# The order of work at attention's entry, its state carry on VectorE, and routing's gates after its row numbers

### Which function is being tuned?

```python
# B, H, S, D = 4, 8, 768, 48; 3072 tokens of 384; 8 experts of width 1024; feed-forward width 2048
mag = np.sqrt(a_re * a_re + a_im * a_im)
scale = np.minimum(mag, 0.999) / (mag + 1e-06)
a_re_n, a_im_n = (a_re * scale, a_im * scale)
for t in range(S):                       # complex state with decay, per head
    new_re = ar * S_re - ai * S_im
    new_im = ar * S_im + ai * S_re
    S_re, S_im = (new_re + kv, new_im)   # kv = outer(k[t], v[t])
    y[:, :, t] = q[:, :, t] @ S_re
# routing and experts, on x = y as tokens
do_compute = x @ w_skip > 0
e_idx = argmax(xc @ w_gate);  gate_w = softmax(xc @ w_gate)[e_idx]
out[do_compute] = xc + gate_w * (relu(xc @ w1[e]) @ w2[e])
# feed-forward
h = x @ w_in;  g = h * np.tanh(sp)       # sp = softplus(h)
return g @ w_out
```

### Which lines change?

In attention, `carry` moves from GpSimd's list into VectorE's; in steps 2 and 3 the evacuations of the turned tiles come ahead of the table load and logarithms of ScalarE, and `log_norm(3)` and `log_re(4)` later; VectorE's wraps, `log_ratio` and `carry_on` change places; TensorE's `carry_turn` moves from the beginning or end of a step to its middle.

In routing, only the token numbers go into the first one-hot table (before: numbers and the gates as a high and a low part); the gates get a table, 24 matmuls and a turn of their own, after the row numbers. Constant tables are prepared by GpSimd, and some small operations of VectorE are merged. VectorE waits with `low_part` until GpSimd has issued the gathers. The numbers of TensorE's `keep_busy` matmuls change, and nine are added behind the first turn of the experts.

```diff
-                    carry(2)
...
                 elif n == 2:
                     result(1)
                     angle(3)
+                    evacuate_three(3)
                     act.preload_act_table_set(LOG_EXP)
                     log_tan(3)
-                    evacuate_three(3)
-                    log_norm(3)
                     evacuate_last(3)
                     columns(2)
+                    log_norm(3)
                 elif n == 3:
-                    log_re(4)
                     result(2)
                     evacuate_three(4)
+                    log_re(4)
                     decays(s)
                     evacuate_last(4)
...
@@ -558,6 +540,19 @@
...
+            def carry(w):
+                rows = LEN[w] - no_carry(w)
+                dve.wait_ge(ge_in, ge_count(w + 1))
+                if w > 1:
+                    dve.wait_ge(g_tr, w - 1)
+                dve.tensor_tensor(g_mid[0:rows], g_rows[0:rows, 0], g_rows[0:rows, 1], ALU.mult).then_inc(g_prod, 1)
+                dve.wait_ge(g_exp, w)
+                dve.wait_ge(g_prod, w)
+                for part in range(2):
+                    op = dve.tensor_tensor(g_both[0:rows, :, part], heads_of(g_mid[0:rows]), heads_of(g_rows[0:rows, 2]),
+                                           ALU.mult)
+                op.then_inc(g_pre, 1)
...
                     wrap(4)
                     add_kv(0)
+                    carry(1)
                     rotate_q(2)
                     wrap(5)
                     log_ratio(2)
...
                 elif n == 2:
                     mask(2)
                     add_kv(2)
+                    wrap(s)
                     rotate_q(4)
                     log_mag(3)
-                    wrap(s)
                     wrap(s + 1)
-                    log_ratio(3)
-                    carry_on(2)
+                    carry(2)
                 elif k == 0:
                     mask(n)
                     if w < NU:
                         log_mag(w)
                         wrap(s + 1)
-                    advance(n)
+                    if n % NC < CK:
+                        add_kv(n)
                     rotate_q(n + 2)
                     if w < NU:
                         wrap(s + 2)
+                    if n % NC < CK:
+                        carry_on(n)
+                    if w < NU:
                         log_ratio(w)
                 elif k == 1:
                     mask(n)
+                    if n == 3:
+                        carry_on(2)
+                        wrap(s + 2)
+                        log_ratio(3)
                     if w + 1 < NU:
                         tangent(w + 1)
                     advance(n)
-                    if n == 3:
-                        wrap(s + 2)
                     rotate_q(n + 2)
                     if w < NU:
                         highest(w)
@@ -704,9 +705,11 @@
                     mask(n)
                     advance(n)
                     rotate_q(n + 2)
+                    if w < NU:
+                        carry(w)
                     if w + 1 < NU:
+                        wrap(START[w + 1])
                         lowest(w + 1)
-                        wrap(START[w + 1])
...
-                if k == 0 and n > 2 and w - 1 < NU:
-                    pe.wait_ge(state_ok, kv_index(n))
-                    carry_turn(w - 1)
...
                 elif n == 3:
+                    turn(4, range(3))
                     angle_sums(s + 2)
+                    pe.wait_ge(kv_read, 3)
+                    carry_turn(2)
...
-                if more:
+                if more and n != 3:
...
+                if k == 0 and n > 2 and w - 1 < NU:
+                    pe.wait_ge(kv_read, kv_index(n) + (c < CK))
+                    carry_turn(w - 1)
...
                 mm.then_inc(y_sum, 1)
-                if n == 2:
-                    pe.wait_ge(kv_read, 3)
-                    carry_turn(2)
...
+            pool.wait_ge(iotas, 5)
+            pool.tensor_copy(number_f[:, :, 0], number[:]).then_inc(tables, 1)
+            pool.tensor_copy(iota_ef[:], iota_e[:]).then_inc(tables, 1)
+            pool.memset(allone[:], 1.0).then_inc(tables, 1)
+            pool.memset(cum[:, 0:1], 0.0).then_inc(tables, 1)
+            pool.memset(off[:, E_N], float(2 * TL * TILE)).then_inc(tables, 1)
+            pool.memset(first[:, 0:1], 0.0).then_inc(tables, 1)
...
-            pool.memset(slots_T, 0.0).then_inc(ids_padded, 1)
...
+            pool.memset(mark[:], 0.0).then_inc(begun, 1)
...
-            keep_busy(25)
-            pe.wait_ge(in_tile_ok, 3)
+            keep_busy(14)
+            pe.wait_ge(in_tile_ok, 1)
             for j in range(NT):
                 if j % (NT // SLOT_PARTS) == 0:
                     pe.wait_ge(slot_ok, j // (NT // SLOT_PARTS) + 1)
-                mm = pe.matmul(ps[0:3 * MAX_TILES, 7, 0:TILE], in_tile[:, j], in_slot[:, j], start=(j == 0), stop=(j == NT - 1))
+                mm = pe.matmul(ps[0:MAX_TILES, 7, 0:TILE], in_tile[:, j], in_slot[:, j], start=(j == 0), stop=(j == NT - 1))
             mm.then_inc(by_slot, 1)
             pe.wait_ge(slots_copied, 1)
-            pe.transpose(ps[0:TILE, 6, 0:P], slots_T, ident[:]).then_inc(by_tile, 1)
-            keep_busy(24)
+            pe.transpose(ps[0:TILE, 6, 0:MAX_TILES], slots_T, ident[0:MAX_TILES, 0:MAX_TILES]).then_inc(by_tile, 1)
+            keep_busy(10)
+            pe.wait_ge(gate_ok, 1)
+            for j in range(NT):
+                mm = pe.matmul(ps[0:MAX_TILES, 5, 0:TILE], gate_tile[:, j], in_slot[:, j].bitcast(F32), start=(j == 0), stop=(j == NT - 1))
+            mm.then_inc(by_gate, 1)
+            keep_busy(4)
+            pe.wait_ge(slots_copied, 2)
+            pe.transpose(ps[0:TILE, 4, 0:MAX_TILES], gates_T, ident[0:MAX_TILES, 0:MAX_TILES]).then_inc(by_gate, 1)
+            keep_busy(8)
...
-            dve.memset(allone[:], 1.0)
-            dve.tensor_copy(number_f[:, :, 0], number[:])
-            dve.memset(off[:, E_N], float(2 * TL * TILE))
-            link(dve.tensor_copy(iota_ef[:], iota_e[:]))
-
-            link(dve.tensor_scalar(do[:], lg[:, :, E_N], 0.0, None, ALU.is_gt))
+            dve.wait_ge(tables, 6)
             dve.wait_ge(diff_ok, 1)
-            link(dve.tensor_scalar(eq, diff, 0.0, None, ALU.is_equal))
-
-            link(dve.scalar_tensor_tensor(eq, eq, -float(E_N), iota_ef[:], ALU.mult, ALU.add))
+            link(dve.scalar_tensor_tensor(eq, diff, 0.0, iota_ef[:], ALU.is_equal, ALU.mult))
             link(dve.tensor_reduce(emin[:], eq, AX.X, ALU.min))
-            link(dve.tensor_tensor(emin[:], emin[:], do[:], ALU.mult))
-            link(dve.tensor_scalar(cls[:, 0], emin[:], float(E_N), None, ALU.add))
+            link(dve.scalar_tensor_tensor(cls[:, 0], lg[:, :, E_N], 0.0, emin[:], ALU.is_gt, ALU.mult))
             dve.tensor_tensor(hot[:], iota_c[:], cls[:].broadcast_to([P, NE1, NT]), ALU.is_equal).then_inc(hot_ok, 1)
...
-            link(dve.tensor_copy(gw_hi[:], gw[:]))
-            link(dve.tensor_tensor(gw_lo[:], gw[:], gw_hi[:].bitcast(F32), ALU.subtract))
 
             dve.wait_ge(counts, 1)
-            link(dve.tensor_copy(tot[:], ps[:, 5, 0:NE1 * NT]))
-            link(dve.tensor_tensor_scan(cum[:], allone[:], tot[:], 0.0, ALU.mult, ALU.add))
-            link(dve.tensor_tensor(cum[:], cum[:], tot[:], ALU.subtract))
-            dve.tensor_tensor(pos[:].rearrange("p e t -> p (e t)"), ps[:, 4, 0:NE1 * NT], cum[:], ALU.add)
-
-            link(dve.tensor_copy(base[:, :, 0], cum[:].rearrange("p (e t) -> p e t", e=NE1)[:, :, 0]))
-            link(dve.tensor_tensor(ntile[:], base[:, 1:NE1, 0], base[:, 0:E_N, 0], ALU.subtract))
+            link(dve.tensor_tensor_scan(cum[:, 1:NE1 * NT + 1], allone[:], ps[:, 5, 0:NE1 * NT], 0.0, ALU.mult, ALU.add))
+            ahead = cum[:, 0:NE1 * NT]
+            base = ahead.rearrange("p (e t) -> p e t", e=NE1)[:, :, 0]
+            dve.tensor_tensor(pos[:].rearrange("p e t -> p (e t)"), ps[:, 4, 0:NE1 * NT], ahead, ALU.add)
+
+            link(dve.tensor_tensor(ntile[:], base[:, 1:NE1], base[:, 0:E_N], ALU.subtract))
             link(dve.tensor_scalar(ntile[:], ntile[:], 1.0 / PAIR, (TILE - 0.5) / PAIR, ALU.mult, ALU.add))
             link(dve.tensor_scalar(ntile[:], ntile[:], MAGIC, MAGIC, ALU.add, ALU.subtract))
             link(dve.tensor_scalar(ntile[:], ntile[:], 1.0, None, ALU.max))
-            dve.memset(first[:, 0:1], 0.0)
             link(dve.tensor_tensor_scan(first[:, 1:E_N + 1], allone[:, 0:E_N], ntile[:], 0.0, ALU.mult, ALU.add))
+            link(dve.scalar_tensor_tensor(off[:, 0:E_N, 0], first[:, 0:E_N], float(PAIR), base[:, 0:E_N],
+                                          ALU.mult, ALU.subtract))
+
+            link(dve.tensor_tensor(pos[:], pos[:], off[:].broadcast_to([P, NE1, NT]), ALU.add))
             dve.tensor_copy(first_i[:], first[0:1]).then_inc(tiles_begun, 1)
```

(49 more changed lines are left out.)

### What did one profiled run look like?

How to read it: one execution, slowest core, us unless ns; L and a number is a source line. 1 busy time by engine, 2 the same in 40 slices (tenths; PEclk the granted TensorE clock), 3 DMA queues, 4 the chain that set the end, 5 groups by cost and what they waited for, 6 DMA issues and landing times. The chain is left out here.

```text
span 894.5 us, 15322 instructions
## 1 busy us (share of the span) xinstructions
PE 845.0 (94%) x5931; PEld 787.5 (88%) x5931; DVE 580.9 (65%) x836; ACT 523.7 (59%) x807; POOL 159.6 (18%) x165
## 2 busy tenths in 40 slices
PE   5779999999998979999998999999999999999998
PEld 4567778777796879999998889999999999999997
DVE  5795898889653867688644665555555555656553
ACT  7785889877643215556425556556555655555554
POOL 2542345335420043323320000000000000000000
PEclk8997999999999989999999999999999999999999
DMA  4431343411316055667531120000001000000000
GB/s 161 139 121 41 107 161 107 133 54 55 110 43 229 3 190 191 251 240 269 197 86 59 54 62 27 27 27 27 27 1 43 12 27 27 27 27 1 27 1 27
DMA packets 27239, 76.50 MB, mean 86 GB/s; under 512 B 3624, under 2 KB 16800, under 8 KB 25120
## 3 DMA queue, kind: packets, MB, share of 16 engines
q1 hardware_dynamic: 24864, 69.33, 22.9%
q0 software_dynamic: 2304, 6.20, 2.2%
HBM read 63.22 MB, written 12.19 MB: 84 GB/s over the span
## 5 line engine op out<-in xcount | busy, mean ns | idle before, releaser
L1776 DVE SCALAR_TENSOR_TENSOR tb<-tb,ps_ffn 128x384 f32<-128x384 f32 x128 | 65.2, 551 | 111.7 <-ACT tb L1725 111.7
L1804 PE MATMUL ps_ffn<-x_hi,w_ffn_hi 128*128 128x384 f32 x384 | 130.0, 339 | 3.8 <-DVE tb L1776 3.7
L1804 PE MATMUL ps_ffn<-w_ffn_hi,g_hi 128*128 128x384 f32 x384 | 131.6, 343 | 1.0 <-DVE g_lo L1784 1.0
L1806 PE MATMUL ps_ffn<-w_ffn_hi,g_lo 128*128 128x384 f32 x384 | 129.5, 337 | 0.0
L1805 PE MATMUL ps_ffn<-w_ffn_lo,g_hi 128*128 128x384 f32 x384 | 129.5, 337 | 0.0
L1805 PE MATMUL ps_ffn<-x_lo,w_ffn_hi 128*128 128x384 f32 x384 | 129.1, 336 | 0.0
L1806 PE MATMUL ps_ffn<-x_hi,w_ffn_lo 128*128 128x384 f32 x384 | 129.0, 336 | 0.0
L1721 ACT ACTIVATE tb<-tb 128x768 f32<-128x768 f32 x64 | 54.2, 846 | 91.8 <-DVE tb L1770 91.8
L1784 DVE TENSOR_TENSOR g_lo<-tb,g_hi 128x768 fp32r<-128x768 f32 x64 | 61.3, 959 | 58.4 <-ACT g_hi L1732 58.4
L1732 ACT ACTIVATE g_hi<-tb 128x768 fp32r<-128x768 f32 x64 | 54.2, 847 | 69.4 <-DVE tb L1776 69.4
L1804 PEld LDWEIGHTS ps_ffn<-x_hi,w_ffn_hi 128*128 128x128 f32 x384 | 72.1, 188 | 6.8 <-DVE tb L1776 5.8
(11 more groups left out here) (225 smaller groups left out, 1854.3 us busy)
## 6 DMA issues: line engine op xcount, KB each, us to landing
w_raw<-w_in SPq DMA_DIRECT2D x16, 1536.0 KB, 6.8
qk<-qk_in SPq DMA_DIRECT2D x24, 384.0 KB, 3.4
v<-v_in SPq DMA_DIRECT2D x24, 192.0 KB, 3.4
x_all<-x_sb SPq DMA_DIRECT2D x4, 1152.0 KB, 4.7
xg<-x_all SPq DMA_DIRECT2D x24, 192.0 KB, 2.6
out<-ob SPq DMA_DIRECT2D x24, 192.0 KB, 1.9
re<-a_re_in SPq DMA_DIRECT2D x7, 576.0 KB, 4.0
im<-a_im_in SPq DMA_DIRECT2D x7, 576.0 KB, 5.0
```

The lines of the kernel that those rows point to most:

```text
L1776: dve.scalar_tensor_tensor(t[:, f], t[:, f], 1.0, psH[j % 2][:, f], ALU.subtract, ALU.mult)\
L1804: pe.matmul(out_ap, l_hi, r_hi, start=start, stop=False)
L1806: return pe.matmul(out_ap, l_lo, r_hi, start=False, stop=stop)
```

### What were the times without the change?

| what | us |
|---|---|
| median of three runs | 896.7 |
| the profiled execution, its own time | 896.24 |
| its span in the profile | 894.5 |
| TensorE matmul busy | 845.0 (94%) |
| VectorE busy | 580.9 (65%) |
| ScalarE busy | 523.7 (59%) |
| GpSimd busy | 159.6 (18%) |

### What was predicted before the run?

TensorE was taken to bound attention but to be starved at its entry. From 896.7 us, 6.4 us for attention (8 us less 1.6 us for the carry) and 1.5 us for routing gave 888.8 us, range 883 to 895.

### Faster or slower?

Faster: a run takes 0.65% less time than it did.

The kernel after the change takes 890.31 us (median of nine runs, 888.68 to 892.81) against 897.74 us (nine runs, 893.65 to 900.63): a ratio of 0.9935, with a 95% interval of 0.9920 to 0.9951. That is 7.4 us between the medians, and 5.8 us (4.4 to 7.2) by the ratio. The profiled executions are 892.77 us after and 896.24 us before, so the two traces stand for only 3.5 us of it; both are single executions.

What follows compares the result with a forecast made beforehand.

Steps and rivals of the forecast that it cites:

- main term: Attention's entry, steps 2 and 3: evacuating and wrapping first brings step 3's first y product to 74 to 75 us, 8 us gained.
- four terms: Attention's entry 8 us gained, the carry on VectorE 1.6 us lost, later attention steps zero, routing 1.5 us gained.
- The entry's term: Attention's steps 2 and 3: first y product from 82.67 to 74 to 75 us, 8 us gained including the slow-clock stretch.
- the forecast order: VectorE at the entry: angle sums, rotation, log_mag, wrap, carry, masks, carry_on, then log_ratio(3) done by about 73.5 us.
- The carry's engine: Carry on VectorE: an estimated 1.6 us, delaying step 0's second rotation and log_ratio(2), leaving 6.4 us of attention's gain.
- The feared way to the other side: VectorE's 1.6 us carries ahead of masks or rotations, with late gates, eat the gain: 902 us; 0.07 for over 0.5% slower.
- The later steps: Attention after the entry: one carry more on VectorE per three steps but fewer stretched operations, counted at zero.
- That conversion: Experts' first tiles: nine matmuls may keep the clock, but GpSimd's chain for the second tile's rows makes most gain a wait.

### Why was the prediction right?

The prediction was 888.8 us with a range of 883 to 895, and 0.76 for faster by over half a per cent. The kernel took 890.31 us, 0.65% less than before (0.49% to 0.80% by the interval). The prediction summed up a saving of 7.9 us from a median of three runs, 896.7 us; by the ratio the saving is 5.8 us (4.4 to 7.2). Its outcome was right and its main term was right in kind, but none of its four terms had its size, and that the sum came near is partly luck.

**The main cause is the order of work in attention's steps 2 and 3.** These are rows of the kernel before:

```profile
60.33 1.28 ACT L466 ACT_TABLE_LOAD   x1
...
61.63 1.16 ACT L333 ACTIVATE vk<-vk 128x1152 f32<-128x1152 f32 x1
...
62.70 1.54 ACT L386 ACTIVATE qkT<-ps_att 96x512 f32<-96x512 f32 x3
...
63.33 0.64 PE L764 MATMUL ps_att<-ident,krot 128*96 128x128 f32 x4 [1.03 <-ACT qkT L386]
...
64.68 1.35 DVE L540 SCALAR_TENSOR_TENSOR wk<-vk,wk 128x1152 f32<-128x1152 f32 x1
...
67.23 1.62 PE L744 MATMUL ps_att<-frac,last_row 128*128 128x384 f32 x2 [3.26 <-DVE frac L559]
```

ScalarE loads a table and takes the logarithm of the tangent (L333) before it evacuates the turned q and k of step 3 (L386), and the fourth tile waits behind `log_norm` as well, until 68.32 us. TensorE waits 1.03 us for these evacuations and then 3.26 us for VectorE's first angle wrap (`frac`), which stands behind a rotation and `log_mag` (L540). It is busy for 0.94 us of the stretch from 62 to 66 us, and then works at a granted clock of about a half. With the evacuations first and the wrap ahead of the rotation, it is busy for 3.98 us of the same stretch, at full clock. The kernel before with this reordering alone, nothing else of the change, took 890.25 us against 895.48 us, a ratio of 0.9935, and the whole change has 0.9935 too. There are eight traces, of the kernels before and after and of six variants with parts of the change. Between the y columns of steps 1 and 2 (a y column is the copy of a step's finished y) lie 16.7 us in both traces with the old order of steps 2 and 3, and 9.9 us in all six with the new one, whichever engine does the carry. It was not tested which of the moves, ScalarE's, VectorE's or TensorE's, does more.

**The entry's term was mis-sized: 8 us, less 1.6 us for the carry.** The prediction put the first y product of step 3 at 74 to 75 us. It came at 77.24 us (82.67 us before), 5.4 us earlier. In part that is the execution: this trace passes step 1's y column 1.6 us later than the trace before, at a clock of 0.61 instead of 1.00 from 40 to 44 us, and the kernel with only steps 2 and 3 reordered, the carry still on GpSimd, passes it just as late (57.0 us). Counted from that column the product comes after 20.3 us instead of 27.3 us, 7.1 us gained. VectorE's part was forecast too short in two places: `log_mag` took 2.15 us instead of 1.35 us beside GpSimd's rotation, and a third angle wrap of 1.1 us, which the forecast order left out, stands ahead of `log_ratio(3)`. That operation ended at 75.6 us instead of 73.5 us, with the late start in it. TensorE was busy for 2.85 us of the stretch from 70 to 74 us, and the clock fell after all, to 0.62 and 0.52 between 74 and 82 us. The prediction had counted the half clock as gone with the hole. At half clock step 3's y column follows its first product after 6.1 us instead of 4.2 us, so that 5.2 us of the gain are left there, counted again from step 1's column. In the trace of the kernel that does not hold the weight split back, whose attention is the same, the clock stayed at 1.00 from 70 to 82 us and this distance was 4.2 us; in the other five traces with the new order the clock fell there. That VectorE's operation stretches there is the hazard which the Trainium skill, in "SBUF — State Buffer", section "Who interferes with whom", describes: a VectorE operation with two inputs in SBUF and a GpSimd operation that reads SBUF contend for a port pair, and one of them waits. The stretched `log_mag` (2.15 against 1.35 us) agrees with that.

**The carry's engine was expected to cost 1.6 us at the entry and nothing later.** With the carry put back on GpSimd, and all else as after, the kernel took 889.18 us, ratio 0.9919 with an interval of 0.9890 to 0.9949, against 0.9935 with it on VectorE. No difference is shown, and one of 1.6 us is not excluded. In most traces it costs less. `log_ratio(2)` does come 1.3 us later behind the first copy of the state (5.9 against 4.6 us), yet the first two y columns lie 11.6 us apart in seven of the eight traces, with the carry on either engine; and `log_ratio(3)` begins 7.4 us after step 2's y column in the four traces with the carry on VectorE and 7.0 us after it in the two with the new order and the carry on GpSimd, which makes 0.4 us. The eighth trace, of the kernel that does not hold the weight split back, is the exception: it is the only one with the carry on VectorE whose clock was still 1.00 from 40 to 44 us. There TensorE waits 0.98 us for `log_ratio(2)`, its clock is 0.50 from 48 to 52 us, and the two columns lie 15.5 us apart. One trace does not say how often that happens. The feared way to the other side, carries in VectorE's list that eat the gain and give 902 us, did not happen.

**The later steps were counted at zero.** Their new order alone gave 0.9970, with an interval of 0.9945 to 0.9996, so it is worth something by itself: in the timeline of the kernel before, TensorE waits at the head of step 20 for GpSimd's carry,

```profile
240.23 2.49 POOL L214 TENSOR_TENSOR g_both<-g_mid,g_rows 3x384 f32<-3x384 f32 x2
...
242.87 0.51 PE L751 MATMUL ps_att<-ident,g_both 3*96 3x3 f32 x8 [1.39 <-POOL g_both L214]
...
245.23 0.69 DVE L583 TENSOR_TENSOR att<-ps_att,causal 128x512 f32<-128x512 f32 x1 [3.36 <-PE ps_att L787]
```

and its clock then is 0.62 between 244 and 248 us. With the turn of the carry in mid-step the wait and the low clock are gone: from step 18's y column to step 20's it takes 15.9 us in all six traces with the new order of the later steps, and 18.9 and 20.6 us in the two with the old one. Yet the entry alone and the whole change have the same ratio, so no further gain is measured on top of the entry; the intervals are too wide to exclude one of 1 or 2 us. Between steps 3 and 18 the trace after takes 2 us longer than the trace before (148.9 against 146.9 us). The kernel with only steps 2 and 3 reordered takes 148.4 us there and the other traces 148.8 us or more, so the new order of the later steps is not needed for it; what sets it stays open.

**Routing was expected to bring 1.5 us; it brings nothing that can be measured.** The steps up to the experts' begin came as forecast: row numbers 4.8 us earlier (forecast 4.6), then the weight split held back until 307.43 us, 24 gate matmuls in two passes, a turn and keep-busy matmuls behind it, so that the experts begin only 1.2 us earlier (forecast 1 to 2). What the sum missed is what follows. The second pair of tiles waits for rows that GpSimd fetches after a copy of their numbers, and that chain starts with the experts and does not wait for TensorE's products of the first pair. With attention's part alone and the old routing, the kernel took 890.6 us, ratio 0.9932. In that trace the experts happen to begin at the same time as after the change; the second pair's rows release TensorE at 329.07 us in one and at 329.04 us in the other. The first pair at full clock instead of 0.54 to 0.60 thus only turned into a wait of 3.92 us instead of 0.93 us. That conversion was forecast. That the wait would then put the second pair at half clock (0.50 between 328 and 332 us) was not: the third pair begins 2.4 us later than with the old routing, which is more than the 1.2 us that routing had won. The other traces show the same: from the first pair to the third it takes 32.1 to 32.2 us in the four traces with the old routing and 33.9 to 35.0 us in the four with the new one, and from the copy of the logits to the third pair 60.3 to 60.5 us against 60.9 to 62.4 us. So by the traces the new routing loses 0.4 to 2.1 us there; the times of whole runs do not resolve it. The nine matmuls added behind the first turn are not to blame or to thank: without them the kernel took 890.38 us, and its first pair ran at 1.00 as well. The Trainium skill, "TensorE: Matmul & The Clock Gate", section "HAM oscillation — how this bites in real kernels", tells of the same pattern, in which a wait for data between short pieces of matmul work puts the next piece at the lower clock; the 3.92 us wait and the 0.50 behind it agree.

So the sum came out near by terms that offset each other: too much for the entry (8 us, of which 5.2 us are left at step 3's y column in these two traces) and 1.5 us for routing that brought nothing, against 1.6 us charged to a carry that costs 0.4 us in most traces, and nothing counted for the late hole.

### What carries over to other kernels?

Look for the stretch in which the bounding engine is nearly idle and ask which engine's list order, not which engine's load, makes it wait: moving four evacuations ahead of a table load and a logarithm, and one small wrap ahead of a rotation, with the few moves in steps 2 and 3 that go with them, was worth as much as all of this change. Count a hole of TensorE twice, once as idle time and once as the half clock behind it, but ask whether a new hole will appear a few microseconds on. A gain ahead of a chain that another engine paces (here GpSimd's gather of the next rows) becomes a wait, and a longer wait can cost the clock of the work behind it, so shorten that chain first. When two single traces are compared, count from a milestone just ahead of the changed work, and look at the same distance in every trace at hand: absolute times here were off by 1.6 us before the reordered steps had begun.

### What did the runs show of the hardware that was not expected?

- Issuing an indirect gather took 5.03 us when it began during a VectorE product of two SBUF tensors and four more followed (one trace). It took 1.56 to 1.57 us beside that product alone (three traces), and 1.78 to 1.80 us with the old routing, where it began during the first of the same four splits (four traces). So the company alone does not set it; the 5.03 us did not delay the experts.
- A copy of 112x2 numbers on GpSimd took 4.24 us beside VectorE's four weight splits (3.56 us together). It stands in the chain that paces the second pair.
- The same attention code (the change, with the carry on VectorE) began its first y column at 45.4, 44.2, 42.5 and 43.8 us in four traces: shifts of 2.9 us this early are in the executions, not in the code. From 40 to 44 us the granted clock was 1.00 in the trace with 42.5 us and 0.57 to 0.61 in the other three.
